# Bias net evaluated per distance with rows in natural order, first turn of q and k inside it, and the start of the first MoE stage inside the end of attention

**Profile.** How to read it: one execution, slowest core, us unless ns; L and a number is a source line. 1 busy time by engine, 2 the same in 40 slices (tenths; PEclk the granted TensorE clock), 3 DMA queues, 4 the chain that set the end, 5 groups by cost and what they waited for, 6 DMA issues and landing times.

```text
span 1106.3 us, 18896 instructions
## 1 busy us (share of the span) xinstructions
PE 1048.8 (95%) x6648; PEld 921.8 (83%) x6648; DVE 557.0 (50%) x1313; ACT 510.1 (46%) x1082; POOL 313.1 (28%) x544
## 2 busy tenths in 40 slices
PE   5869999999999889999999999999999999999997
PEld 2348777777777679999999999999998999989996
DVE  8948667766667522322223222675444454444543
ACT  7958666666667443221212122554344343443432
POOL 5028667766767456000000023560000000000000
PEclk9989999999999999999999999999999999999999
DMA  3561241332421134000000011221001010010101
GB/s 129 206 210 44 51 143 34 87 108 51 122 59 42 50 95 133 1 1 0 0 0 0 0 39 57 88 84 29 1 1 28 0 29 0 0 28 0 29 1 29
DMA packets 80798, 55.61 MB, mean 50 GB/s; under 512 B 44896, under 2 KB 66400, under 8 KB 80736
## 3 DMA queue, kind: packets, MB, share of 16 engines
q1 hardware_dynamic: 80736, 54.82, 17.1%
HBM read 39.46 MB, written 15.34 MB: 50 GB/s over the span
## 4 chain that ended last, share of the span: by engine, by line
PE 78%; DVE 8%; issue 6%; DMA 2%; SPq 2%; ACT 2%; POOL 1%; DVEq 1%; ACTq 0%
PE ps L1000 38%; PE ps L1044 18%; PE ps L1012 7%; PE ps L926 4%; PE ps L956 4%; PE ps L944 4%; DVE s_sb L752 3%; DVE xT L715 2%; DMA bias_h<-bias_scratch 2%; DVE k_lo L770 2%; PE ps L911 1%; DVE pt_t L761 1%; ACT probs L577 1%; DVEq L715 1%; SPq L288 1%
## 5 line engine op out<-in xcount | busy, mean ns | idle before, releaser
L1000 PE MATMUL ps<-x_hi,w_hi 128*128 128x384 f32 x816 | 274.6, 336 | 3.8 <-DVE x_lo L792 3.5
L1000 PE MATMUL ps<-x_hi,w_lo 128*128 128x384 f32 x816 | 274.4, 336 | 0.0
L1000 PE MATMUL ps<-x_lo,w_hi 128*128 128x384 f32 x816 | 273.8, 336 | 0.0
L752 DVE CUSTOM_DVE_ANT_0 s_sb<-ps,bias_h 128x576 f32<-128x576 f32 (+1 forms) x160 | 120.1, 752 | 84.5 <-issue 60.5
L502 POOL TENSOR_TENSOR w_lo<-raw,w_hi 128x256 fp32r<-128x256 f32 x108 | 83.5, 805 | 277.4 <-ACT w_hi L611 277.4
L1000 PEld LDWEIGHTS ps<-x_hi,w_hi 128*128 128x128 f32 x816 | 153.8, 188 | 9.1 <-issue 4.0
L1000 PEld LDWEIGHTS ps<-x_lo,w_hi 128*128 128x128 f32 x816 | 153.7, 188 | 3.9
L1000 PEld LDWEIGHTS ps<-x_hi,w_lo 128*128 128x128 f32 x816 | 153.6, 188 | 0.0
L577 ACT ACTIVATE probs<-s_sb,row_min 128x576 f32<-128x576 f32 (+1 forms) x160 | 124.7, 779 | 40.9 <-DVE row_min L752 40.8
L461 POOL TENSOR_SCALAR probs<-probs,row_inv 128x512 f32<-128x512 f32 (+1 forms) x160 | 108.7, 693 | 90.4 <-DVE row_inv L732 88.7
L1044 PE MATMUL ps<-w_hi,g_lo 128*128 128x512 f32 x288 | 113.9, 395 | 0.0
(11 more groups left out here) (95 smaller groups left out, 1662.6 us busy)
## 6 DMA issues: line engine op xcount, KB each, us to landing
bias_scratch<-probs SPq DMA_DIRECT2D x36, 288.0 KB, 2.1
bias_h<-bias_scratch SPq DMA_DIRECT2D x7, 1152.0 KB, 6.6
raw<-in_moe_w_out SPq DMA_DIRECT2D x22, 256.0 KB, 3.1
raw<-in_moe_w SPq DMA_DIRECT2D x18, 256.0 KB, 3.0
out<-o_sb SPq DMA_DIRECT2D x36, 128.0 KB, 2.4
q_in<-in_q SPq DMA_DIRECT2D x32, 128.0 KB, 2.3
k_in<-in_k SPq DMA_DIRECT2D x32, 128.0 KB, 2.4
v_in<-in_v SPq DMA_DIRECT2D x32, 128.0 KB, 2.3
```

Of the source, the lines that this page charges most:

```text
L752: dve.tensor_tensor_reduce(halves(s_sb[0:n, (par + t) % 2, :]), score_ps(m, t)[0:n], halves(bias_h[0:n, par, t, :]), 1.0, 3.0e38, ALU.add, ...
L1000: last = pe.matmul(ps[:, bank, 0:BLK], w[:, at:at + P], x[:, kt, :], start=(kt == 0 and n == 0), stop=(kt == KT - 1 and n == 2))
```

**Old kernel.**

- the profiled execution's time, and its span: 1108.04 us, 1106.3 us
- PE busy, share of the span: 1048.8 us, 95%
- DVE, ACT, Pool busy: 557.0, 510.1, 313.1 us
- mean granted TensorE clock: 0.993
- 23 to 58 us: busy DVE, ACT, PE of 35.00 us: 35.00, 34.95, 28.81 us
- last bias copy on ACT (L529) starts, takes: 62.81, 0.74 us
- last store of the bias landed: 66.61 us
- first sum of scores and bias on DVE (L752) starts: 71.38 us
- first transposes of probabilities (L956) start: 79.00 us
- 380 to 395 us: PE busy of 15.00 us: 9.30 us
- 404 to 1094 us: PE busy of 690.00 us: 690.00 us

**Reference program.**

```python
def _attn_ref(q, k, v, w1, b1, w2):          # q, k, v: (4, 8, 576, 64), hidden 32
    scores = (1.0 / np.sqrt(D)) * np.matmul(q, k.transpose(0, 1, 3, 2))
    pos = np.arange(S)
    rel = (pos[:, None] - pos[None, :]).astype(np.float32)
    psi_rel = np.log1p(np.abs(rel))
    psi_i = np.log1p(np.maximum(pos[:, None].astype(np.float32), 1.0))
    x = (psi_rel / psi_i)[..., None]
    bias = np.maximum(x @ w1 + b1, 0.0) @ w2
    scores = scores + bias.transpose(2, 0, 1)[None, :, :, :]
    attn = np.exp(scores - np.max(scores, axis=-1, keepdims=True))
    attn = attn / (np.sum(attn, axis=-1, keepdims=True) + 1e-09)
    return np.matmul(attn, v)
def _moe_ref(x, w1, w2, w3, w_out):          # x: (2304, 512), d_ff 768
    return np.maximum(np.maximum(x @ w1, x @ w2), x @ w3) @ w_out
def _moe2_ref(x, w_in, w_out):               # d_ff 2048, beta = 1
    h = x @ w_in
    g = np.where(h >= 1, h, np.where(h <= -1, 0.0, (h + 1) ** 2 / 4))
    return g @ w_out
# out = _moe2_ref(_moe_ref(_attn_ref(...) as (2304, 512), ...), ...)
```

**Patch.**

`hid` and the stored bias are indexed by the distance |i - j|: `log_t` has 577 entries, a group of 16 rows computes only the `reach(s)` distances that it needs (304 to 577), and PE reads them once backwards and once forwards, in three column segments where there were two, 592 columns in all. The store writes each row one element further left than the row before (`skew`). The four buffers `bias_o` lie in `p_t`, `hid` has three buffers in place of four, and the loops are written out. q, the bias and the output have their rows in natural order; the bias is loaded tile by tile with a semaphore for each, tiles 0 to 3 of head 0 while the net runs, and later tiles as each is used up. Head 0's q and k are transposed (`step(-1)`) ahead of group 10 on PE. Near the end of attention two units of weights are loaded, block 0 of x and units 0 and 1 are split after step 32, one product runs after step 32 and two after the last step. An output tile is stored by one DMA in place of two.

```diff
-    ZERO_AT = S - G4
-    LTW = ZERO_AT + S
+    LTW = S + 1
+    BW = S + SUP
+    HB = BW // 2
+    RS = S + 2 * SUP
...
+        def ring(s):
+            return s if s < TURN else s + 2              # TURN = 10
+        def reach(s):
+            return max(S - s * SUP, (s + 1) * SUP + 1)
+        def segments(s):
+            left = (s + 1) * SUP
+            for c in range(2):
+                a, b = c * HB, (c + 1) * HB
+                if a < left:
+                    end = min(b, left)
+                    yield c, slice(0, end - a), slice(left - a, left - end, -1)
+                if b > left:
+                    at = max(a, left)
+                    yield c, slice(at - a, HB), slice(at - left, b - left)
...
 (sync)
-                load(q, q_in, i % B, 2 * (i // B) + e, e, qk_in[e], "(p t) d -> p t d")
-                load(k, k_in, i % B, 2 * (i // B) + e, e, qk_in[e], "(t p) d -> p t d")
+                load(q, q_in, i % B, 2 * (i // B) + e, e, qk_in[e])
+                load(k, k_in, i % B, 2 * (i // B) + e, e, qk_in[e])
+            def load_bias(hp, e, t):
+                sp.dma_start(bias_h[0:rows[t], e, t, :],
+                             bias_d[t * P:t * P + rows[t], 2 * hp + e, :]).then_inc(bias_in[e][t], 16)
+            def store_bias(s):
+                sp.wait_ge(bias_sb, s + 1)
+                skew = bias_f[s * SUP * H * RS:(s + 1) * SUP * H * RS + SUP].rearrange("(i x) -> i x", i=SUP)
+                sp.dma_start(skew[:, 0:H * RS].rearrange("i (h r) -> i h r", h=H)[:, :, 0:BW],
+                             bias_o[:, s % 4, :]).then_inc(bias_free[s % 4], 16)
+            def first_bias(t, stored):
+                for e in range(4):
+                    sp.wait_ge(bias_free[e], 16 * ((stored - 1 - e) // 4 + 2))
+                load_bias(0, 0, t)
+            for s in range(NSUP):
+                store_bias(s)
+                if s >= 4 and (s - 4) % 8 == 7:
+                    first_bias((s - 4) // 8, s - 3)
+            first_bias(T, NSUP)
+            for t in range(NT):
+                load_bias(0, 1, t)
...
+                if i == PAIRS // 2 - 3:
+                    weights(0)
+                    weights(1)
                 for e in range(2):
                     if i + 2 < PAIRS // 2:
                         load_qk(2 * (i + 2) + e)
                     if i % B == B - 1 and i + 1 < PAIRS // 2:
-                        sp.wait_ge(s_bias, NT * (2 * i + e + 1))
-                        load_bias((i + 1) // B, e)
+                        for t in range(NT):
+                            sp.wait_ge(s_bias, NT * (2 * i + e) + t + 1)
+                            load_bias((i + 1) // B, e, t)
...
-                    for half in range(2):
-                        sp.dma_start(out_rows(2 * (b * TT + t) + half),
-                                     o_sb[half * HALF:(half + 1) * HALF, t, :]).then_inc(d_free[t], 16)
+                    sp.dma_start(out[b * BLK + t * P:b * BLK + (t + 1) * P, :], o_sb[:, t, :]).then_inc(d_free[t], 16)
...
 (scalar)
-            act.activation(log_t[:, :], log_t[:, :], ACT.Abs, bias=nquad[:, 0:1]).then_inc(a_act, 1)
+            def hidden_act(s):
+                if s >= HIDS:                            # HIDS = 3
+                    act.wait_ge(bias_ps, s - HIDS + 1)
+                act.activation(hid[s % HIDS][:, 3, 0:reach(s)], log_t[:, 0:reach(s)], ACT.Relu,
+                               scale=row_sc[:, s * 4 + 3:s * 4 + 4], bias=b1c[:, 0:1]).then_inc(hid_act, 1)
+            for s in range(2, NSUP):
+                hidden_act(s)
+                bias_copy(s - 2)
+                if s == TURN + 2:
+                    step(-1)
...
-            split_weights(0)
-            split_x(0, None, None, 0, c_x_hi)
-            split_weights(1)
+            for m in STEPS[1:]:
+                step(m)
+                if m == PAIRS:
+                    split_x(0, None, None, 0, c_x_hi)
+                    split_weights(0)
+                    split_weights(1)
...
+            split_weights(2)                             # after attention's last copy
 (vector)
+            for m in STEPS[1:]:
+                step(m)
+                if m == PAIRS:
+                    split_x(0, c_x_hi, c_x_ok)
+                    low_weights(0)
+            dve.wait_ge(o_ok, PAIRS)
+            low_weights(2)
...
 (tensor)
+            for s in range(NSUP):
+                if s == TURN:
+                    pe.wait_ge(bias_sb, TURN - 2)
+                    step(-1)
...
+                for c, cols, at in segments(s):
+                    for g in range(4):
+                        last = pe.matmul(ps[32 * g:32 * g + 32, 2 * (ring(s) % 4) + c, cols], w2b[:, :],
+                                         hid[s % HIDS][:, g, at], start=True, stop=True)
+                last.then_inc(bias_ps, 1)
+            pe.wait_ge(bias_sb, NSUP - 1)
...
+            def first_item(i):
+                if i == 0:
+                    pe.wait_ge(s_bias, NT * PAIRS)
+                pe.wait_ge(w_ok, i // 2 + 1)
+                last = product(H_BANK_C[i], unit_c(0, i, 0), 0, c_x_ok if i == 0 else None, c_x_used, False)
+                last.then_inc(c_h, 1)
+            for m in STEPS[1:]:
+                step(m)
+                if m == PAIRS:
+                    first_item(0)
+            first_item(1)
+            first_item(2)
```

More of the change, by code:

```diff
@@ L76, in build @@
         xT_flat = xT[:, :, :].rearrange("p k n -> p (k n)")
-        assert KT * TOK >= 4 * G4 * S
-        hid = [xT_flat[:, e * G4 * S:(e + 1) * G4 * S].rearrange("p (g j) -> p g j", g=G4) for e in range(4)]
+        HIDS = 3
+        assert KT * TOK >= HIDS * G4 * LTW
+        hid = [xT_flat[:, e * G4 * LTW:(e + 1) * G4 * LTW].rearrange("p (g c) -> p g c", g=G4) for e in range(HIDS)]
         ident = sb("ident", [P, P])
@@ L154, in build @@
         bias_free = [sem(f"bias_free{e}") for e in range(4)]
-        bias_in = [sem(f"bias_in{e}") for e in range(2)]
+        bias_in = [[sem(f"bias_in{e}_{t}") for t in range(NT)] for e in range(2)]
         qk_in = [sem(f"qk_in{e}") for e in range(2)]
@@ L285, in _, with load @@
             sp.wait_ge(staged_zero, 3)
-            def load(x, x_in, b, h, e, s, rows):
+            def load(x, x_in, b, h, e, s):
                 sp.dma_start(x_in[:, e, 0:T, :],
-                             x[b, h, 0:MAIN, :].rearrange(rows, t=T)).then_inc(s, 16)
+                             x[b, h, 0:MAIN, :].rearrange("(t p) d -> p t d", t=T)).then_inc(s, 16)
                 sp.dma_start(x_in[0:HALF, e, T, :], x[b, h, MAIN:S, :]).then_inc(s, 16)
@@ L336, in _ @@
[L336 to L341, removed]
-                for e in range(4):
[L343 to L348, removed]
@@ L392, in weights @@
                 sp.dma_start(dst, b).then_inc(raw_in[e], 16)
-            for u in range(U1 + U2):
+            load_qk(2)
+            load_qk(3)
+            for i in range(PAIRS // 2):
+                if i:
+                    load_v(i)
+                if i == PAIRS // 2 - 3:
+                    weights(0)
+                    weights(1)
+                for e in range(2):
+                    if i + 2 < PAIRS // 2:
+                        load_qk(2 * (i + 2) + e)
+                    if i % B == B - 1 and i + 1 < PAIRS // 2:
+                        for t in range(NT):
+                            sp.wait_ge(s_bias, NT * (2 * i + e) + t + 1)
+                            load_bias((i + 1) // B, e, t)
+            for u in range(EARLY, U1 + U2):
                 weights(u)
             for t in range(TT):
[L399 to L407, removed]
+                sp.sem_inc(d_free[t], 16)
             for b in range(NBLK):
@@ L487, in step, with low_weights @@
                         normalise_tails(1, PART_A)
+            def low_weights(u):
+                at = unit_at(u)
+                pool.wait_ge(w_hi_ok, u + 1)
+                for c in range(0, UNIT, PIECE):
+                    last = pool.tensor_tensor(w_lo[:, at + c:at + c + PIECE], raw[:, u % 2, c:c + PIECE],
+                                              w_hi[:, at + c:at + c + PIECE].bitcast(F32), ALU.subtract)
+                last.then_inc(w_ok, 1)
             dup(0)
@@ L492, in _ @@
                 step(m)
+            pool.wait_ge(w_ok, 1)
+            low_weights(1)
             pool.wait_ge(o_ok, PAIRS)
[L496 to L504, removed]
+            pool.wait_ge(w_ok, 3)
+            for u in range(3, U1 + U2):
+                low_weights(u)
         @block.scalar
@@ L510, in _, with bias_copy @@
             act.activation(row_sc[:, :], row_sc[:, :], ACT.Ln, bias=1.0).then_inc(a_act, 1)
-            act.wait_ge(iota_ok, 2 * G4 + 2)
-            act.activation(log_t[:, :], log_t[:, :], ACT.Abs, bias=nquad[:, 0:1]).then_inc(a_act, 1)
-            act.wait_ge(a_act, 2)
+            act.wait_ge(iota_ok, G4 + 2)
             act.activation(log_t[:, :], log_t[:, :], ACT.Ln, bias=1.0).then_inc(a_act, 1)
             act.wait_ge(a_dve, 5)
```

(134 more changed lines are left out.)

70 lines of the change are left out of this document (24 added, 46 removed).

**Effect.** The edit saved 1.2% of the run time.

The changed kernel took 1094.62 us (median of 4 runs, 1093.63 to 1096.08), the kernel before beside it 1107.65 us: a ratio of 0.9883, 95% interval 0.9866 to 0.9900. Cut at four events that both traces have, the difference lies as follows.

What follows compares the result with a forecast made beforehand. PE streams MoE products gaplessly from 404 to 1094 us, unchanged; ACT paces the bias net ahead. Gains 2.5 + 4.4 + 5.0 + 0.5 = 12.4 us give 1095.3 us, between 1090.5 and 1101.5.

Steps and rivals of the forecast that it cites:

- The start gives 2.5 us, with ACT at the net's pace: Kernel start through the bias net: ACT sets the pace, last copy some 2 us earlier; 2.5 us gained, shorter setup included.
- The 7 us between ACT's last copy in the net and the first scores are not won: Between bias net and attention: Pool still waits for head 2's k, behind the bias loads, so these 7 us stay.
- Changes of head pair give 1.5 us three times, 4.4 us: Attention's three changes of head pair: loading tile by tile removes a wait of 1.5 us each, 4.4 us in all.
- The start of the first MoE stage inside attention gives 5.0 us: End of attention: one early product, two right behind; second set starts near 398.2 us, gaining 5.0 us; last outputs may slip 2 us.
- One DMA in place of two at the very end gives 0.5 us: Last output stores: one DMA in place of two gains 0.5 us.
- The strongest way to a slower kernel, matmuls that cost by their number: Bias net on PE: 1.5 times 45.2 us, 22.6 us more work, ending near 1111 us; slower by over 0.2% 0.05.

**Why the prediction was right, and where some of its steps missed.**

1095.3 us were forecast and 1094.62 us measured. The main cause of the measured outcome is the start of the first MoE stage inside attention: 6.2 of 12.2 us by the two traces, and with that start alone put back behind attention the kernel took 1102.30 us. The steps of attention made 4.1 us, 2.9 of them at the three changes of head pair, where bias tiles are now waited for one at a time; single output stores made 2.1 us. The start of the kernel made next to nothing.

- *The start gives 2.5 us, with ACT at the net's pace.* This term was mis-sized, and the pace was named wrongly. Between the two profiles the start lost 0.17 us; in the profiles of seven kernels that have this start unaltered, this one among them, the first transposes of probabilities lay between 77.29 and 79.17 us, median 78.45, against 79.00 in the one profile before. ACT's quarter of the bias net's hidden layer did become 4.5 us shorter, but DVE held the pace for most of 30 to 59 us, as it had without a gap, ACT nearly as full, before the change. It had 7.1 us less to do and ended 1.7 us earlier, after 2.9 us of waiting for the copy of head 0's k that was put among the groups, 1.8 us of waiting for a free buffer of the hidden layer and 0.8 us of work on k. The shorter setup gave nothing: the hidden layer started at 6.20 us, 6.14 before. Then the 0.94 us by which ACT's last copy came earlier were lost: the last store took 4.33 us to land in place of 3.03, the issues between it and k of head 2 took 0.4 us more, with two more loads among them, and the load of k took 0.6 us less. The forecast took the store's time as unchanged.
- *The 7 us between ACT's last copy in the net and the first scores are not won, since Pool waits for head 2's k.* Right, and shown: with q and k of heads 2 and 3 loaded during the bias net the kernel took 1087.43 us, 7.2 us less. The first sum of scores and bias did move from 71.4 to 62.7 us, and then PE, DVE and ACT were idle from 72 to 79 us.
- *Changes of head pair give 1.5 us three times, 4.4 us, because loads go tile by tile.* The stretch that holds them, from the first to the last transposes of probabilities, gave 4.08 us, but that it came so close is luck. 1.5 us was read at the first change; two steps took 20.87, 20.45 and 20.10 us at the three changes against 19.40 us otherwise, so there were 3.2 us to be had, and 2.9 were. The other 1.1 us came from steps that the forecast left alone; what shortened them was not tested. Half of the mechanism missed too. With the loads held back until the old head was used up nothing was lost (1094.72 us), since SP's queue was full of loads of v, q and k until later than that. With DVE waiting for all five tiles at once the stretch grew by 4.97 us and the kernel took 1100.99 us; with the large load of before the change put back, waited for whole, the stretch grew by 2.56 us and the kernel took 1099.14 us. What counts is that DVE starts on the first tile while the others are on their way.
- *The start of the first MoE stage inside attention gives 5.0 us.* The mechanism was right, the size too small: 6.19 us, from 30.32 to 24.13 us between the last transposes of probabilities and the first products with `w_out`. Attention's last outputs were delayed by 1.43 us (13.51 us from the last transposes to the end of the last output, 12.08 before), not by 2; the next products did not wait for the last copy of the outputs (0.45 us); and 0.30 us of waits inside the second set of products went away too. With the splits and all first products put back behind attention's last copy PE waited 3.48 us, and its first 72 products then took 3.1 us longer than at full clock. Moving only the first product behind attention cost 0.57 us, so it is having the splits done early, not the filled idle time, that pays. The Trainium skill (TensorE: Matmul & The Clock Gate, The HAM clock gate) says that TensorE falls to its lower clock when it has been idle; the traces agree: the granted clock was 0.50 (1.2 GHz) from 392 to 396 us, right behind that wait, and 1.00 (2.4 GHz) throughout where the products followed at once.
- *One DMA in place of two at the very end gives 0.5 us.* Too small by a factor of four: 2.06 us. With each output tile stored by two DMAs again, rows in natural order, the last copy and last stores took 6.57 us again, 4.53 with one, so neither row order nor one more issue of 0.5 us is the size of it. The last three tiles' six DMAs kept SP's queue busy for 3.67 us, three whole ones for 1.30 us. The Trainium skill (DMA: Bandwidth & Descriptors, Rules for kernel authors) advises one transfer of 128 partitions in place of two of half the partitions, and this case bears it out.
- *The strongest way to a slower kernel, matmuls that cost by their number.* It did not come: 864 of them took 44.2 us, 576 had taken 45.2 us, with 592 columns in place of 576.

The total is right within 0.7 us, and that is partly luck: it hides a start that was over by 2.7 us and two terms, the MoE start and the last stores, that were under by 2.8 us together.

**What to carry to other kernels.**

When a first stage gets faster, follow the queue that issues the next stage's loads: here 7 us lay behind one load at the end of it, which the earlier scores could not touch. Read a cost at each place where it falls before multiplying it: the cost read as 1.5 us at the first change of head pair was 1.05 and 0.70 us at the next two. Where a stage waits for a whole transfer, give each piece that the consumer takes its own semaphore; loading it earlier may bring nothing, if the queue is full. Have the first operands of a stream of matmuls ready before the stage ahead of it ends: here the wait was paid once with 3.48 us, and again with 3.1 us at the lower clock.

**What the runs showed of the hardware.**

- Narrower rows bring little on DVE: at a mean of 440 columns in place of 576 the 108 operations took 48.0 us in place of 55.1, 0.44 us against 0.51 us each.
- Three output DMAs of 128 partitions were issued in 1.30 us, six of 64 partitions in 3.67 us, so a half took 0.61 us and a whole one 0.43 us of SP's queue.
- Stores of rows that start 4 bytes further left each landed in 3.7 us (median), in 2.7 us without the skew, and in 2.1 us with the dense rows of before. A skewed store held SP's queue for 0.52 us, one without skew for 0.32 us, one of before for 0.33 us. The Trainium skill (DMA: Bandwidth & Descriptors, How a descriptor splits into AXI transactions) says that the first transaction of a descriptor that does not start on a 256-byte boundary starts at the boundary below it, so that more beats are spent; its examples are of bytes fetched, and these rows are written. The numbers point the same way, but no run counts transactions or beats, and the rows without skew did not all start on such a boundary either (their pitch is 2432 bytes).
- Where all of a head's bias was waited for, five transfers gave 21.70, 21.43 and 20.93 us for the two steps at the three changes of head pair, one large and one small transfer of the same bytes 20.69, 20.14 and 20.17 us; one profile of each, and the times of the two kernels overlap.
